# Linear-attention stage: VectorE two units ahead of TensorE, and no carried state at the ends

## The edit

`khat` and `behind` get three buffers and `qhat` four. VectorE's preparation is split into `prepare_k` and `prepare_q`, and both are done for two units ahead, with the update of the state between them. Units 0 to 3 (the first chunk) no longer make or add a carried state: ScalarE copies their contribution to the state, and nothing is cleared ahead. Units 20 to 23 (`KEPT` = 20 and up) no longer transpose `khat`, make a contribution or update a state.

```diff
+    KEPT = U - B
-            ("khat", [P, 2, NP * P], F32), ("behind", [P, 2, RUN], F32), ("qhat", [P, 3, NP * P], F32)
+            ("khat", [P, 3, NP * P], F32), ("behind", [P, 3, RUN], F32), ("qhat", [P, 4, NP * P], F32)
...
                 wait(sp, y_made, i - VD + 1)
-                wait(sp, kv_made, i - VD + 1)
+                wait(sp, kv_made, min(i - VD + 1, KEPT))
...
-            g.memset(state[:], 0.0).then_inc(zeroed, 1)
...
                 last.then_inc(scored, 1)
+                if i >= KEPT:
+                    return
                 wait(pe, k_nat_in, i)
...
             def attend(i):
...
+                                        start=p == 0, stop=i < B, skip_group_check=True)
+                if i < B:
+                    last.then_inc(y_made, 1)
             def add_carried(i):
-                pe.wait_ge(decayed, i + 1)
+                if i < B:
+                    return
+                pe.wait_ge(decayed, i - B + 1)
...
             def add_to_state(i):
+                if i >= KEPT:
+                    return
...
-                wait(pe, updated, i)
+                wait(pe, updated, min(i, KEPT))
...
+            def first_state(i):
+                act.wait_ge(kv_made, i + 1)
+                s.copy(state[:, i, :, :].rearrange("p n e -> p (n e)"), ps_v).then_inc(updated, 1)
...
             for i in range(U):
                 unit(i)
                 if i > 0:
                     take_x(i - 1)
+                if i < B:
+                    first_state(i)
...
-                wait(dve, scored, i - 1)
-                wait(dve, k_nat, i - 1)
+                wait(dve, scored, i - 2)
+                wait(dve, k_nat, min(i - 2, KEPT))
...
             def update(i):
+                if not B <= i < KEPT:
+                    return
...
-            prepare(0)
+            for i in range(2):
+                prepare_k(i)
+                prepare_q(i)
             for i in range(U):
-                if i + 1 < U:
-                    prepare(i + 1)
+                if i + 2 < U:
+                    prepare_k(i + 2)
                 update(i)
+                if i + 2 < U:
+                    prepare_q(i + 2)
```

More of the change, by code:

```diff
@@ L111, in build @@
             nc.sbuf_usable_end,
-            ("qk_t", [P, QD, 2, NP, P], F32), ("khat", [P, 2, NP * P], F32), ("before", [P, RUN], F32),
-            ("al_t", [P, QD, RUN + 1], F32), ("behind", [P, 2, RUN], F32), ("qhat", [P, 3, NP * P], F32), ("khn", [P, NP * P], F32),
+            ("qk_t", [P, QD, 2, NP, P], F32), ("khat", [P, 3, NP * P], F32), ("before", [P, RUN], F32),
+            ("al_t", [P, QD, RUN + 1], F32), ("behind", [P, 3, RUN], F32), ("qhat", [P, 4, NP * P], F32), ("khn", [P, NP * P], F32),
             ("att", [P, 2, 2, NP, P], F32), ("state", [P, B, NP, D], F32), ("carried", [P, 3, NP, D], F32),
@@ L427, in scores @@
                         half = slice(r * HALF, (r + 1) * HALF)
-                        last = t.matmul(ps_s[r][:, p * P:(p + 1) * P], lhsT=khat[half, i % 2, p * P:(p + 1) * P],
-                                        rhs=qhat[half, i % 3, p * P:(p + 1) * P], start=True, stop=True)
+                        last = t.matmul(ps_s[r][:, p * P:(p + 1) * P], lhsT=khat[half, i % 3, p * P:(p + 1) * P],
+                                        rhs=qhat[half, i % 4, p * P:(p + 1) * P], start=True, stop=True)
                 last.then_inc(scored, 1)
+                if i >= KEPT:
+                    return
                 wait(pe, k_nat_in, i)
                 for p in range(NP):
-                    last = t.transpose(ps_n[:, p * P:(p + 1) * P], khat[:, i % 2, p * P:(p + 1) * P], ident[:])
+                    last = t.transpose(ps_n[:, p * P:(p + 1) * P], khat[:, i % 3, p * P:(p + 1) * P], ident[:])
                 last.then_inc(k_nat, 1)
@@ L441, in attend @@
                     for r in range(2):
-                        t.matmul(ps_y[r * HALF:(r + 1) * HALF, p * P:(p + 1) * P], lhsT=v_nat[:, i % VD, 2 * p + r, :],
-                                 rhs=att[:, i % 2, r, p, :], start=p == 0, stop=False, skip_group_check=True)
+                        last = t.matmul(ps_y[r * HALF:(r + 1) * HALF, p * P:(p + 1) * P],
+                                        lhsT=v_nat[:, i % VD, 2 * p + r, :], rhs=att[:, i % 2, r, p, :],
+                                        start=p == 0, stop=i < B, skip_group_check=True)
+                if i < B:
+                    last.then_inc(y_made, 1)
             def add_carried(i):
-                pe.wait_ge(decayed, i + 1)
+                if i < B:
+                    return
+                pe.wait_ge(decayed, i - B + 1)
                 for p in range(NP):
@@ L450, in add_carried @@
                         last = t.matmul(ps_y[r * HALF:r * HALF + D, p * P:(p + 1) * P], lhsT=carried[half, i % 3, p, :],
-                                        rhs=qhat[half, i % 3, p * P:(p + 1) * P], start=False, stop=True,
+                                        rhs=qhat[half, i % 4, p * P:(p + 1) * P], start=False, stop=True,
                                         skip_group_check=True)
@@ L509, in _ @@
                     add_carried(i - 1)
-            pe.wait_ge(updated, U)
+            pe.wait_ge(updated, KEPT)
             turn_channels(U - 2)
@@ L684, in unit @@
                     s.copy(att[:, i % 2, r, :, :].rearrange("p n t -> p (n t)"), ps_s[r][:, :]).then_inc(att_in, 1)
-                act.wait_ge(k_nat, i + 1)
-                wait(act, kv_made, i)
-                s.copy(khn[:], ps_n[:, :]).then_inc(k_nat_in, 1)
+                if i < KEPT:
+                    act.wait_ge(k_nat, i + 1)
+                    wait(act, kv_made, i)
+                    s.copy(khn[:], ps_n[:, :]).then_inc(k_nat_in, 1)
                 if i > 1:
                     keep(i - 2)
-                carry_state(i)
+                if i >= B:
+                    carry_state(i)
             def carry_state(i):
@@ L698, in carry_state @@
                     last = s.activation(carried[:, i % 3, p, :], state[:, i % B, p, :], ACT.Copy,
-                                        scale=behind[:, i % 2, p * SEG:p * SEG + 1])
+                                        scale=behind[:, i % 3, p * SEG:p * SEG + 1])
                 last.then_inc(decayed, 1)
+            def first_state(i):
+                act.wait_ge(kv_made, i + 1)
+                s.copy(state[:, i, :, :].rearrange("p n e -> p (n e)"), ps_v).then_inc(updated, 1)
             def take_x(i):
@@ L726, in _ @@
                        ident[:, r * HALF:r * HALF + D].unsqueeze(1).to_broadcast([P, NP, D])).then_inc(picked, 1)
-            act.wait_ge(zeroed, 1)
             for i in range(U):
@@ L766, in _ @@
             keep(U - 1)
-            act.wait_ge(updated, U)
+            act.wait_ge(updated, KEPT)
             w3_high_part(1)
@@ L873, in segments, with prepare_k @@
                 return ap.rearrange("p (n t) -> p n t", n=NP)
-            def prepare(i):
+            def prepare_k(i):
                 a = al_t[:, i % QD, :]
@@ L879, in prepare @@
                 wait(dve, inverted, i)
-                back = behind[:, i % 2, :]
-                wait(dve, decayed, i - 1)
+                back = behind[:, i % 3, :]
+                wait(dve, decayed, i - 2 - B)
                 wait(dve, before_made, i)
@@ L890, in prepare, with prepare_q @@
                 dve.wait_ge(qk_in[i % QD], 16 * times(i, QD))
-                wait(dve, scored, i - 1)
-                wait(dve, k_nat, i - 1)
-                d.tensor_tensor(segments(khat[:, i % 2, :]), qk_t[:, i % QD, 1, :, :], segments(back)[:, :, 1:SEG],
+                wait(dve, scored, i - 2)
+                wait(dve, k_nat, min(i - 2, KEPT))
+                d.tensor_tensor(segments(khat[:, i % 3, :]), qk_t[:, i % QD, 1, :, :], segments(back)[:, :, 1:SEG],
                                 ALU.mult).then_inc(k_scaled, 1)
+            def prepare_q(i):
+                a = al_t[:, i % QD, :]
                 dve.wait_ge(inverted, i + 1)
@@ L899, in prepare @@
                 dve.wait_ge(before_made, i + 1)
-                wait(dve, scored, i - 2)
-                wait(dve, y_made, i - 2)
-                d.tensor_tensor(segments(qhat[:, i % 3, :]), qk_t[:, i % QD, 0, :, :], segments(before[:, :])[:, :, 1:SEG],
+                wait(dve, scored, i - 3)
+                wait(dve, y_made, i - 3)
+                d.tensor_tensor(segments(qhat[:, i % 4, :]), qk_t[:, i % QD, 0, :, :], segments(before[:, :])[:, :, 1:SEG],
                                 ALU.mult).then_inc(q_scaled, 1)
             def update(i):
+                if not B <= i < KEPT:
+                    return
                 dve.wait_ge(kv_made, i + 1)
-                dve.wait_ge(decayed, i + 1)
+                dve.wait_ge(decayed, i - B + 1)
                 d.tensor_tensor(state[:, i % B, :, :].rearrange("p n e -> p (n e)"), ps_v,
@@ L972, in _ @@
                         if n == 0:
-                            dve.wait_ge(zeroed, 4)
```

(1 more changed line is left out.)

## The program it belongs to

```python
state = np.zeros((B, H, D, D))
for t in range(S):                      # S = 768, D = 48
    state = alpha[:, :, t, :, None] * state + np.einsum('bhd,bhe->bhde', k[:, :, t], v[:, :, t])
    y[:, :, t] = np.einsum('bhd,bhde->bhe', q[:, :, t], state)
x = y.transpose(0, 2, 1, 3).reshape(B * S, H * D)
e_idx = argmax(x @ w_gate)              # one expert per row, with softmax and sigmoid weights
x = weight * (relu(x @ w1[e]) @ w2[e])
out = ((x @ v1) * (x @ v2)) @ w3 @ w_out
```

## The kernel as it stood

| | before |
|---|---|
| median of 3 runs | 790.93 us (790.46 to 795.41) |
| profiled execution, its own time | 785.73 us |
| its span | 784.0 us, granted clock 0.998 |
| TensorE busy over the span | 766.3 us (98%) |
| VectorE busy over the span | 316.5 us (40%) |
| VectorE busy from 20 to 40 us | 16.98 us of 20 |
| VectorE busy from 80 to 100 us | 18.49 us of 20 |
| TensorE busy from 80 to 100 us | 18.59 us of 20 |
| DMA moved from 80 to 100 us | 299 GB/s, the DMA engines busy 87% |
| alpha load, issue to landing (median) | 5.1 us |

### Profiler output for the unedited kernel

The page is one execution under the profiler, slowest core; times in us unless marked ns, Lnnn a source line. Parts: engine busy times, 40 slices in busy tenths (PEclk is TensorE's granted clock), DMA queues, the critical chain, the costliest instruction groups (busy, mean ns, idle before and its releaser), DMA issues.

```text
span 784.0 us, 14951 instructions
## 1 busy us (share of the span) xinstructions
PE 766.3 (98%) x5089; PEld 674.0 (86%) x5090; DVE 316.5 (40%) x578; ACT 252.8 (32%) x552; POOL 250.2 (32%) x200
## 2 busy tenths in 40 slices
PE   8999989989999999999999999999999999999998
PEld 7888878878999999999999998888888888888886
DVE  7889997662222222222222224323314333143231
ACT  4665656432222222222222222212312222132130
POOL 3665655446272664535457003200102002000000
PEclk9999999999999999999999999999999999999999
DMA  8887978588474787847487012100111001100001
GB/s 294 288 282 277 300 263 285 197 292 290 161 241 162 251 280 241 280 129 273 146 277 228 30 51 78 41 28 14 41 40 40 17 23 40 40 0 13 28 0 41
DMA packets 43815, 117.68 MB, mean 150 GB/s; under 512 B 5200, under 2 KB 14032, under 8 KB 43776
## 3 DMA queue, kind: packets, MB, share of 16 engines
q1 hardware_dynamic: 19536, 57.77, 22.4%
q0 software_dynamic: 13728, 39.52, 14.8%
q10 hardware_dynamic: 10512, 19.86, 7.6%
HBM read 70.15 MB, written 17.10 MB: 111 GB/s over the span
## 4 chain that ended last, share of the span: by engine, by line
PE 93%; DMA 2%; issue 2%; DVE 1%; ACT 1%; POOL 0%; ACTq 0%; POOLq 0%; DVEq 0%
PE bank L523 60%; PE last_two L523 12%; PE bank L428 4%; PE bank L583 3%; PE bank L442 3%; PE bank L450 3%; PE bank L473 3%; PE bank L433 2%; PE bank L460 1%; PE bank L557 1%; DMA xn<-sorted_x 1%; PE bank L630 1%; DMA xd<-sorted_y,slot 0%; POOL xd L412 0%; DMA al_t<-in_alpha 0%
## 5 line engine op out<-in xcount | busy, mean ns | idle before, releaser
L523 PE MATMUL bank<-xdt,wt 128*128 128x512 f32 x648 | 151.5, 390 | 0.0
L523 PEld LDWEIGHTS bank<-xdt,wt 128*128 128x128 f32 x648 | 121.3, 188 | 25.1
L523 PE MATMUL bank<-wt,ht_r 128*128 x744 | 136.9, 338 | 0.0
L523 PE MATMUL bank<-wt,xt_r 128*128 (+1 forms) x558 | 135.2, 396 | 0.7 <-DVE xt_r L1049 0.5
L331 POOL TENSOR_TENSOR wt<-stage,wt 128x1536 fp32r<-128x1536 f32 x32 | 112.0, 3500 | 54.2 <-DMA wt<-stage 53.8
L523 PEld LDWEIGHTS bank<-wt,ht_r 128*128 128x128 f32 x744 | 128.0, 188 | 0.3 <-issue 0.2
L523 PEld LDWEIGHTS bank<-wt,xt_r 128*128 128x128 f32 x558 | 102.6, 188 | 21.3 <-issue 1.1
L983 DVE TENSOR_TENSOR ht_r<-bank,ht_r 128x512 fp32r<-128x512 f32 x62 | 39.9, 686 | 127.1 <-ACT ht_r L740 127.1
L412 POOL DMA_INDIRECT xd<-sorted_y,slot x24 | 24.8, 1034 | 198.0 <-PE bank L630 155.4
L523 PE MATMUL bank<-c_r,wp 128*128 128x512 f32 x288 | 66.9, 391 | 0.0
L851 ACT CAST c_r<-c_sb 128x512 fp32r<-128x512 f32 x48 | 29.8, 621 | 111.5 <-DVE c_sb L1124 111.5
(11 more groups left out here) (125 smaller groups left out, 965.4 us busy)
## 6 DMA issues: line engine op xcount, KB each, us to landing
wt<-stage POOLq DMA_DIRECT2D x36, 768.0 KB, 5.6
stage<-in_stream SPq DMA_DIRECT2D x32, 768.0 KB, 5.1
qk_t<-in_qk SPq DMA_DIRECT2D x24, 512.0 KB, 5.4
al_t<-in_alpha SPq DMA_DIRECT2D x24, 258.5 KB, 5.1
v_nat<-in_v SPq DMA_DIRECT2D x24, 256.0 KB, 4.2
sorted_y<-yn ACTq DMA_DIRECT2D x31, 192.0 KB, 2.3
xn<-sorted_x ACTq DMA_DIRECT2D x30, 192.0 KB, 2.4
stage<-in_stream ACTq DMA_DIRECT2D x6, 768.0 KB, 5.7
```

The source lines that it names most:

```text
L523: last = t.matmul(dst, lhsT=left(l, c), rhs=right(r, c), start=c == 0 and (l, r) == (HI, HI), stop=c == blocks - 1 and l == LO)
```

## On the chip

| | before | after |
|---|---|---|
| median | 790.88 us (790.46 to 795.41) | 813.79 us (812.16 to 814.85) |
| profiled execution, its own time | 785.73 us | 814.48 us |
| its span | 784.0 us | 812.3 us |
| granted TensorE clock over the span | 0.998 | 0.975 |

A forecast was written before the change was run, and what follows sets the result against it. The prediction took VectorE's own work to bound the middle and set the pace; 1 us from the middle 16 steps, about 2 from the first four and about 2.5 from the last four made 5.5 us: 785.5 us, range 779 to 792.

The forecast's parts named there:

- VectorE's own work, not its order, bounds the middle: Middle 16 steps: VectorE busy 18.49 of 20 us, so preparing further ahead removes no work and gains only 1 us.
- A reading: Middle 16 steps: average 5.60 us against 5.11 in step 20 without waits, so TensorE loses about 0.5 us each.
- The late loads: Middle steps: loads of v wait for the carried product, 17 cases, 65.9 us; next alpha, queued behind, lands 5.1 us later.
- The strongest way to end slower: Middle 16 steps: TensorE waits for the update behind a late-alpha preparation, 0.8 us more each; 799 us; slower by over 1%: 0.07.
- The ends: First and last four steps: removed TensorE and VectorE work gives about 2 us and about 2.5 us.

## Review

### Why the prediction was wrong

**The main cause.** VectorE runs its instructions in the order of its program, so to prepare a unit earlier is to do something else later. Before, its order was update of the state of unit i and routing, then preparation of unit i + 2. The change put the first half of that preparation ahead of the update and the second half ahead of the routing. Part of the routing is to name the expert of each row for a group of units. TensorE needs these names early in the next step, for a rank product, which counts the rows ahead of each row with the same expert; in step 7 the naming now began 5.2 us into the step and not 0.1 us. TensorE stood idle 3.96, 3.91, 3.91 and 6.59 us before the four rank products of the middle 16 steps (4 to 19), 18.4 us in all, where it had not waited before. From those four products to the next steps it then took 20.8 us in all and not the 12.4 us of before (which leaves out one wait of 1.34 us before step 20), 8.4 us more, at a granted clock of 0.50 to 0.62. These 26.8 us are about what those four steps lost on balance, 26.1 us; the other twelve gained 3.1, so the 16 steps lost 23.0 us in the trace. The kernel lost 22.9 us by the medians and 28.3 by the two profiled spans, so that 23.0 comes so near to 22.9 is in part chance. That the lead did it is shown by two runs: the cut ends without the lead took 788.5 us, and the lead without the cut ends 819.6.

**What lets the order do so much harm.** The preparation that was put in front often could not start. SyncE asks for alpha of a unit only after a load of v that waits for the carried product of a unit before, so VectorE waited 23.0 us for alpha in the stage (4.6 before), and all behind it waited too. With alpha, q and k asked for ahead of v, the waits for alpha went and the time fell from 813.8 to 800.2 us. With the naming put back in front of the preparation instead, and the slots assigned right behind the update, it fell to 807.1. With both it was 784.2 us, under the 788.5 of the cut ends alone. So the loss is shown to be these two together: a longer lead in the program than in the loads, and routing queued behind it.

**"VectorE's own work, not its order, bounds the middle": this step failed.** The prediction read 18.49 busy us of 20 and 2.1 us of waits as a sign that order did not matter, and gave the middle 16 steps a gain of 1 us. They lost 23.0 us, while VectorE's busy time in them went only from 82.4 to 84.5 us. With the loads earlier and the naming in front, VectorE was busy 82.9 us in these steps, and they took 87.1 us, 2.5 less than before. Busy time says how much an engine does, not which of its results another engine waits for; the order, with the late loads behind it, was the whole loss. The Trainium skill, page "Perfetto Trace Analysis", section "Tensor Engine Instruction", says that ScalarE, VectorE and GpSimd work strictly first in, first out; the trace agrees, the naming of step 7 starting at 49.42 us, within 0.1 us of the end of the preparation in front of it (49.50). A reading was off as well, but by little: step 20, in which TensorE does not wait, took 5.04 us (117.72 to 122.76) and not 5.11, so each of the 16 steps held 0.56 us to win and not 0.5.

**The late loads: seen, but drawn to a wrong end.** That the loads of v hold back the next alpha was read rightly, and it was right that the preparation would not come earlier. From this the prediction concluded that the middle would change little. It should have gone on: if the preparation cannot come earlier, all that is now behind it comes later.

**The strongest way to end slower was of the right kind, at the wrong instruction.** It had TensorE wait in mid-step for the update of the state, 0.8 us in each of 16 steps, and gave 799 us. In the trace of the changed kernel TensorE's wait ended with the update only once, after 1.7 us. What it waited for was the routing, which stands behind the second half of the preparation as well, in four steps with 3.9 to 6.6 us each, and the lower clock behind each wait was not in the sum at all.

**The ends.** They were to give 4.5 us, 2 in the first four steps and 2.5 in the last four; cut alone, without the lead, they gave 2.5 us, with an interval from 1.2 us of loss to 3.6 us of gain. With the lead in place they gave 5.8 (819.6 less 813.8, in two separate comparisons whose intervals overlap). The sign is likely right, the size is not settled, and it is small beside the lead. In the changed kernel's trace the gain cannot be seen: its first four steps took 20.5 us and not 20.3, its last four 29.3 and not 26.8. In the last step TensorE waited 2.93 us before the scores, and ran the rest of it at a granted clock of 0.52.

**The clock.** Behind the first of the four waits before a rank product the granted clock was 0.51 for 5.5 us, and the attention products took 1.98 us and not 1.09. The two levels are 2.4 and 1.2 GHz. The Trainium skill, page "TensorE: Matmul & The Clock Gate", section "Part 1: The HAM clock gate", names these two states and makes the lower one the default that activity lifts; the trace agrees with 0.51 behind the wait and 1.00 in the next step.

### What to carry to other kernels

Work that an in-order engine does earlier for one consumer it does later for another: before a lead is lengthened, list what then stands behind the new work and who waits for it, above all where it is needed only in some steps. A lead is worth nothing beyond what the loads allow, so the transfers and their order are moved first. Here the change made the kernel 2.8% slower as it stood, and 0.9% faster once the loads came earlier and the naming stood in front; how much of that is due to the lead, and not to the earlier loads or the cut ends, is open, as the earlier loads were not run with a lead of one unit. Idle time on TensorE is priced with the slow clock that may follow it, here 8.4 us on top of 18.4.

### What the runs showed of the hardware

Two waits of the same length did not cost the same. In the run in which VectorE named the experts ahead of the preparation, with the loads as they were, TensorE waited 2.55 us before a rank product at 101.72 us and again at 129.65 us, in steps with the same work before the wait; windows of that run behind each (52 instructions up to the next step, with the first of the next step in the second window):

```profile
101.70:107.30 5.60, 5.58 (x52) 5.06 (x52) 5.42 (x11) 0.00 (x0) 0.00 (x0) 0.50 0.39 155
...
129.60:132.70 3.10, 3.05 (x53) 2.77 (x53) 3.02 (x4) 0.00 (x0) 0.00 (x0) 1.00 0.03 5
```

After the first the clock was 0.50 and the rest of the step took 5.6 us, after the second it was 1.00 and took 3.1 us. So a wait of 2.55 us cost 2.55 us or twice that, and these rows do not tell what decides between the two.
